# The last products of the down projection: from PSUM into the accumulator by VectorE, and one accumulating DMA for each pair where there were two

## The chip, the cores and the metric

One NeuronCore of a Trainium2 chip runs the whole program; the other cores do nothing. The metric is the device time of one execution in microseconds (us). One execution was also profiled, and every time in the sections below is from that one unless the text says otherwise.

## What is computed

A linear attention (retention) with decay feeds two mixture layers. All experts are dense: each one sees every token.

```python
# x: 1536 tokens x 512, from the retention
for e in range(8):                       # first layer, gates P from 8 Sinkhorn rounds
    h = np.maximum(x @ w1[e], 0.0)       # 512 -> 1024
    out += P[:, e:e + 1] * (h @ w2[e])   # 1024 -> 512
...
for e in range(4):                       # second layer, same shapes, gates given
    h = np.maximum(x @ w1[e], 0.0)
    out += p[:, e:e + 1] * (h @ w2[e])
```

## The kernel before

**Splitting.** A float32 product is made of three fp32r matmuls: every operand is held as a high part (a cast, on ScalarE, `..._hi`) and a low part (the original minus the high part, on VectorE through the helper `low`, L1127, `..._lo`), and TensorE adds high*high, high*low and low*high. So each weight and each hidden value passes through both engines before TensorE can use it.

**Units and pairs.** The hidden width of an expert is cut into two halves of 512, so the two layers are 16 and 8 units. A unit handles the 1536 tokens as two *pairs* (p = 0, 1) of 2 x 384 tokens. Six units are plain; 18 are *fast units* (`fast_unit`), 12 in the first layer (f = 0 to 11) and 6 in the second (f = 12 to 17). A fast unit does both matrix products with a Strassen-Winograd scheme: seven block products in place of eight. In the middle of each layer the fast units run in a hardware loop, two units to an iteration (f = 1 to 10; f = 13 to 16).

**Up projection, TensorE (`fast_up`).** The products in order are A11, S2, S3, S1, A12, A22, S4, each of 12 matmuls with 384 columns, written to one of three pairs of PSUM banks, x (banks 0, 1), y (banks 6, 7) and z (banks 2, 3). A22 goes to y, which S3 has filled before, so it waits until VectorE has added S3's result into SBUF (`sum22`, L1356, the first of the `h_summed` events). S3 in turn waits until the banks of the last down projection are empty.

**Down projection, TensorE (`fast_down_proj`).** Seven products P1, P4, P2, P5, P6, P7, P3, each for three row blocks t = 0, 1, 2, six matmuls with 256 columns in each. The results go to the gated accumulator `acc` in these ways:
- P1+P2 and then P6 (`stage_p1`, `stage_u2`): ScalarE multiplies by the gate and writes `stage1` in SBUF; an accumulating DMA issued by GpSimd (POOL) adds `stage1` to the pair's three upper row blocks of `acc` (`add_stage1`, L675).
- P5 and P7 (`add_wy` L1441, `add_u3` L1449): VectorE adds them straight from PSUM to the three lower row blocks.
- P3, the last product (`zy_down`, half of two banks): ScalarE writes `stage2` (`stage_last`, L980), and a second accumulating DMA adds it to the same three upper row blocks (`add_stage2`, L682), after the first has landed.

`stage1` and `stage2` lie over the SBUF of `h_hi`, so ScalarE must not write the next pair's high parts before the DMAs have landed (`a11_high`, `s_high`).

**Weights of the next unit.** Each engine runs its instructions in the order written. GpSimd's order in `fast_unit` is: four sums of w2 blocks for this unit (`w2_sum_of`, L636 to L642), the second staging DMA of the last pair, the first one of pair 0, two sums of the next w1 (L657, L659), the second DMA of pair 0, two more w1 sums (L661, L663), the first DMA of pair 1. So the w2 sums of a unit stand directly behind `add_stage1` of pair 1 of the unit before, and that DMA instruction waits for ScalarE's `stage_u2`. After the fourth w2 sum, ScalarE casts the sums (`t23_high` L952, `t41_high` L956), and then copies the S1 product out of PSUM (`copy_u4`, L899); VectorE makes the low parts (`t23_low`, `t41_low`), and the next instruction on VectorE is `sum22` (L1356), which also needs `copy_u4`.

SyncE loads the raw weights, one block of w1 and one of w2 for each unit, into the same buffer in turn.

Of the kernel before, what the change touches and what calls it, by code (L numbers as in the profile page):

```python
# [9 lines left out]
ALU = mybir.AluOpType  # L10
# [6 lines left out]
DM = HEADS * HD  # L17
# [11 lines left out]
PAIRS = SEQ // BLK  # L29
CPB = BLK // P  # L30
# [69 lines left out]
def retention_moe_moe_kernel(nc, q_t, k_t, k, v, moe_w_gate, moe_w1, moe_w2, moe2_probs, moe2_w1, moe2_w2,  # L100
# [3 lines left out]
    with ctx:  # L104
# [3 lines left out]
        def sem(name):  # L108
            return ctx.enter_context(nc.semaphore(name))
# [67 lines left out]
            h_lo = sb("h_lo", [P, 7, 2, BLK], F32R, moe)  # L177
            acc = sb("acc", [P, NSUB, DM], F32, moe)
        stage1 = staged[:, 0:CPB * DM].rearrange("p (t n) -> p t n", t=CPB)
        stage2 = staged[:, CPB * DM:2 * CPB * DM].rearrange("p (t n) -> p t n", t=CPB)  # L180
        with ExitStack() as first:

            sb("w2_gap", [P, 13312], F32, first)
# [104 lines left out]
        gate_col_ready = sem("gate_col_ready")  # L288
        p1_staged = sem("p1_staged")
        u2_staged = sem("u2_staged")  # L290
        last_staged = sem("last_staged")
        wy_added = sem("wy_added")
        u3_added = sem("u3_added")
        stage1_added = sem("stage1_added")
        stage2_added = sem("stage2_added")

        out_d = out.rearrange("(i p) n -> p i n", p=P)

# [13 lines left out]
        def downs_before(k, p):  # L312
            return PLAIN[k] * (PAIRS * 6) + 6 * p
# [7 lines left out]
        def fast_downs(f, p, product, t):  # L321
            return NDOWN * (PAIRS * f + p) + (CPB * product + t + 1)

        def is_first(f):
            return isinstance(f, int) and f == 0
# [4 lines left out]
        def row_of(p, u):  # L330
            return (CH if u < CPB else 0) + CPB * p + u % CPB
# [16 lines left out]
        def zy_down(t):  # L348

            return psum[:, 2 + t:6 + t:3, HALF:2 * HALF]  # L350
# [51 lines left out]
        def _(sp):  # L402
# [128 lines left out]

            last = 2 * (E1 + E2) - 1
            sp.wait_ge(stage1_added, 16 * PAIRS * N_FAST)
            sp.wait_ge(stage2_added, 16 * PAIRS * N_FAST)
            stores = [(0, 3), (0, 6), (1, 1), (1, 2), (1, 3), (1, 4), (1, 5)]
            for p, n in stores:
                sp.wait_ge(acc_written, downs_before(last, p) + n)
# [11 lines left out]
        def _(pool):  # L549
# [115 lines left out]
            def add_stage1(f, p):  # L665

                n = PAIRS * f + p
                pool.wait_ge(acc_written, downs_before(2 if f < N_FAST_1 else L1_LAST + 1, 1) + 2 * CPB)
                pool.wait_ge(acc_scaled, 4 * CPB)
                if n > 1:  # L670
                    pool.wait_ge(stage2_added, 16 * (n - 1))
                pool.wait_ge(p1_staged, CPB * n + CPB)
                pool.wait_ge(u2_staged, CPB * n + CPB)
                rows = acc[:, row_of(p, 0):row_of(p, CPB - 1) + 1, :]
                pool.dma_start(rows, stage1, accum_op=ALU.add).then_inc(stage1_added, 16)  # L675

            def add_stage2(f, p):
                n = PAIRS * f + p
                pool.wait_ge(stage1_added, 16 * n + 16)
                pool.wait_ge(last_staged, CPB * n + CPB)  # L680
                rows = acc[:, row_of(p, 0):row_of(p, CPB - 1) + 1, :]
                pool.dma_start(rows, stage2, accum_op=ALU.add).then_inc(stage2_added, 16)  # L682

            def fast_unit(f):
                for n in range(4):
                    w2_sum_of(f, n)
                if f not in (0, N_FAST_1):
                    add_stage2(f - 1, 1)
                add_stage1(f, 0)
                w1_sum_of(f, 0)  # L690
                w1_sum_of(f, 1)
                add_stage2(f, 0)
                w1_sum_of(f, 2)
                w1_sum_of(f, 3)
                add_stage1(f, 1)

            for f in range(N_FAST_1):
                fast_unit(f)
            add_stage2(N_FAST_1 - 1, 1)
            for n in range(CH, 2 * CH):  # L700
                sums_low(n)
            for f in range(N_FAST_1, N_FAST):
                fast_unit(f)
            add_stage2(N_FAST - 1, 1)


        @block.scalar
        def _(act):
# [136 lines left out]
            def unit(k, p, x2=None, first=False, after_fast=None):  # L845
                for half in range(2):
                    hidden_copy(k, p, 0, half, U_P1)
                if first:
                    split_w1_high(0, 1)
                for half in range(2):  # L850
                    hidden_copy(k, p, 1, half, U_U2)
                if first:
                    sums_high(CH - 2)
                    first_w2_high(0)
                if x2 is not None:
                    x2_high(x2)
                for half in range(2):
                    hidden_copy(k, p, 3, half, U_U4)
                if first:
                    first_w2_high(1)  # L860
                if after_fast is not None:

                    act.wait_ge(stage1_added, 16 * PAIRS * after_fast)
                    act.wait_ge(stage2_added, 16 * PAIRS * after_fast)
                for half in range(2):
                    act.wait_ge(summed, sums_before(k, p) + (half + 1))
                    hidden_high(2 + half, 1, ups(half, U_U4))
                    act.wait_ge(up_done, ups_before(k, p) + (2 * 4 + half + 1))
                    hidden_high(half, 1, up_psum(ON_X, half))
                if first:  # L870
                    sums_high(CH - 1)
                    logits_to_sbuf(0)
                if x2 is not None:
                    sums_high(x2)
                for half in range(2):
                    act.wait_ge(summed, sums_before(k, p) + (2 + half + 1))
                    hidden_high(half, 0, ups(half, U_P1))
                for half in range(2):
                    act.wait_ge(summed, sums_before(k, p) + (4 + half + 1))
                    hidden_high(2 + half, 0, ups(half, U_U2))  # L880
# [37 lines left out]
                nc.scalar.activation(h_hi[:, H_A12, :, :], x_pair, ACT.Relu).then_inc(fast_h_hi[H_A12], 1)  # L918

            def s_high(f, p, m):  # L920
                if m == H_S1 and not (is_first(f) and p == 0):

                    act.wait_ge(stage2_added, 16 * (PAIRS * f + p))
                act.wait_ge(h_mixed, 4 * (PAIRS * f + p) + {H_S1: 1, H_S2: 2, H_S3: 3, H_S4: 4}[m])
                nc.scalar.copy(h_hi[:, m, :, :], h_raw[:, m, :, :]).then_inc(fast_h_hi[m], 1)  # L925

# [44 lines left out]
                act.wait_ge(fast_down, fast_downs(f, p, D_P6, t))  # L971
                nc.scalar.mul(stage1[:, t, HALF:DM], x_down(t), gate_col[:, row:row + 1]).then_inc(u2_staged, 1)  # L972

            def stage_last(f, p, t):
                row = row_of(p, t)
                act.wait_ge(fast_down, fast_downs(f, p, D_P3, t))
                if t == 0:

                    act.wait_ge(u3_added, CPB * (PAIRS * f + p) + CPB)
                nc.scalar.mul(stage2[:, t, :].rearrange("p (m n) -> p m n", m=2), zy_down(t),  # L980
                              gate_col[:, row:row + 1]).then_inc(last_staged, 1)

            def fast_unit(k, f, gate, col):
                if not is_first(f):

                    act.wait_ge(last_staged, PAIRS * CPB * f)
                copy_p1(k, 0, 0)
                copy_p1(k, 0, 1)
                gate_column(gate, col)
# [18 lines left out]
                stage_u2(f, 0, 0)  # L1008
                stage_u2(f, 0, 1)
                stage_u2(f, 0, 2)  # L1010
                stage_last(f, 0, 0)
                stage_last(f, 0, 1)
                copy_p1(k, 1, 0)
                stage_last(f, 0, 2)
                copy_p1(k, 1, 1)
                copy_u2(k, 1)
                w1_high(k, f, W_A11)
# [19 lines left out]
                stage_u2(f, 1, 0)  # L1037
                stage_u2(f, 1, 1)
                stage_u2(f, 1, 2)
                stage_last(f, 1, 0)  # L1040
                stage_last(f, 1, 1)
                stage_last(f, 1, 2)

            unit(0, 0, first=True)
            logits_to_sbuf(1)
# [39 lines left out]
        def _(dve):  # L1085
# [358 lines left out]
            def add_u3(f, p, t, gate, col):  # L1444
# [4 lines left out]
                nc.vector.scalar_tensor_tensor(a, x_down(t).unsqueeze(1).to_broadcast([P, 2, HALF]),  # L1449
                                               gate[:, i, bass.ds(col, 1)], a, ALU.mult, ALU.add).then_inc(u3_added, 1)  # L1450

            def fast_unit(k, f, gate, col):
                t23_low(f)
                t41_low(f)
# [19 lines left out]
                add_u3(f, 0, 0, gate, col)  # L1474
                add_u3(f, 0, 1, gate, col)
                add_u3(f, 0, 2, gate, col)
                w1_low(f, W_A11)
                sum22(k, f, 1)
                w1_low(f, W_S1)
# [19 lines left out]
                add_u3(f, 1, 0, gate, col)  # L1499
                add_u3(f, 1, 1, gate, col)  # L1500
                add_u3(f, 1, 2, gate, col)
                w1_low(f, W_S4)
                w1_low(f, W_S3)

            def after_fast(f):

                dve.wait_ge(u3_added, PAIRS * CPB * f)
                dve.wait_ge(stage1_added, 16 * PAIRS * f)
                dve.wait_ge(stage2_added, 16 * PAIRS * f)

            hidden(0, 0, first=True)
            for u in range(2 * CPB):
# [101 lines left out]
        def _(pe):  # L1614
# [120 lines left out]
            def x_read_by_fast(n, pairs):  # L1735

                if n == 0:
                    pe.wait_ge(fast_h_lo[H_A12], pairs)
                    pe.wait_ge(h_mixed, 4 * pairs)
                else:  # L1740
                    pe.wait_ge(u3_added, CPB * pairs)
                    pe.wait_ge(last_staged, CPB * pairs)

            def up(k, p, first=False, gates_out=False, x2=None):

# [86 lines left out]
            def fast_up(k, f, p):  # L1832
                n = PAIRS * f + p
                layer_starts = isinstance(f, int) and f in (0, N_FAST_1) and p == 0
                for w, x, kind, start in FAST_PRODUCTS:
# [8 lines left out]
                    if w == W_S3 and layer_starts:  # L1844
                        pe.wait_ge(acc_written, downs_before(2 if f == 0 else L1_LAST + 1, 1) + 2 * CPB)
                    elif w == W_S3:

                        pe.wait_ge(u3_added, CPB * n)
                        pe.wait_ge(last_staged, CPB * n)
                    if w == W_S1:  # L1850
                        pe.wait_ge(u2_copied, n + 1)
                    if w == W_A22:
# [142 lines left out]
```

## Time and profile before

| | |
|---|---|
| Runs | median 1512.1 us of 3 (1511.29 to 1512.64) |
| The profiled execution | 1511.9 us, span from first to last instruction 1510.2 us |
| TensorE busy | 1494.4 us, 99% of the span |
| VectorE busy | 1061.9 us, 70% |
| ScalarE busy | 759.0 us, 50% |
| GpSimd busy | 311.0 us, 21% |
| Granted TensorE clock, mean | 0.998 |
| Staging DMAs | 72 of 768 KB, 5.8 us from issue to landing |

Engines are named PE (TensorE), PEld (its weight loads), DVE (VectorE), ACT (ScalarE), POOL (GpSimd), SP (SyncE). Matmuls overlap: the durations shown for them are longer than the steps from one start to the next, and a row's "idle before" counts from the modelled end of the one before. A releaser in square brackets is what ended the idle time in front of an instruction. L12 is line 12 of the kernel. Buffers with a number are written without it: `w_sum` stands for `w1_sum` and `w2_sum`.

### The profile page before, as it was taken

What the parts mean: (1) busy time and instruction counts of PE and PEld (TensorE: products, weight loads), DVE (VectorE), ACT (ScalarE), POOL (GpSimd) and SP (SyncE); (2) the same over time, 40 slices, a digit from 0 to 9 for tenths busy, and PEclk for the clock granted to TensorE, in tenths of its full rate; (3) what the DMA queues carried; (4) which work ended last, traced back from release to release, by engine and by line L of the source; (5) the groups of instructions that cost most, each with busy time, mean ns of one, the idle gap of its engine ahead of it and who ended that gap; (6) DMA issues with size and microseconds to landing.
All of it is one profiled execution on the core that took longest, in us unless ns stands there. A gap on an engine that the chain in (4) does not pass through costs nothing.

```text
span 1510.2 us, 26452 instructions
## 1 busy us (share of the span) xinstructions
PE 1494.4 (99%) x10250; PEld 1454.3 (96%) x10250; DVE 1061.9 (70%) x1401; ACT 759.0 (50%) x1297; POOL 311.0 (21%) x261
## 2 busy tenths in 40 slices
PE   8999999999999999999999999999999998999999
PEld 8999989999999999999999999999899998999998
DVE  7756856678767776786687677576577676777763
ACT  5422324556556556555565565243455654556531
POOL 6100001312232122123122321021112211122100
PEclk9999999999999999999999999999999999999999
DMA  9100101443343343333433433300033432344321
GB/s 353 59 24 33 56 1 57 91 92 98 79 100 72 97 90 90 87 80 90 90 97 75 100 75 98 71 29 28 29 98 85 98 75 68 98 91 91 96 65 63
DMA packets 44848, 123.50 MB, mean 82 GB/s; under 512 B 3168, under 2 KB 3680, under 8 KB 44768
## 3 DMA queue, kind: packets, MB, share of 16 engines
q0 software_dynamic: 10368, 56.63, 19.0%
q1 hardware_dynamic: 34256, 65.65, 12.9%
q8 instruction: 57, 0.93, 0.2%
q14 instruction: 23, 0.19, 0.0%
q10 hardware_dynamic: 144, 0.10, 0.0%
HBM read 62.59 MB, written 3.15 MB: 44 GB/s over the span
## 4 chain that ended last, share of the span: by engine, by line
PE 93%; issue 3%; DMA 1%; POOL 1%; DVE 1%; ACT 0%; SPq 0%; POOLq 0%; DVEq 0%
PE psum L1894 12%; PE psum L1892 12%; PE psum L1890 12%; PE psum L1862 11%; PE psum L1864 11%; PE psum L1866 11%; PE psum L1806 4%; PE psum L1805 4%; PE psum L1804 4%; PE psum L1780 4%; PE psum L1782 4%; PE psum L1784 4%; DMA qt_in<-in_q_t 1%; DVE w_lo L1127 0%; PE psum L1731 0%
## 5 line engine op out<-in xcount | busy, mean ns | idle before, releaser
L1894 PE MATMUL psum<-w_hi,h_lo 128*128 128x256 f32 x1512 | 427.8, 283 | 0.0
L1892 PE MATMUL psum<-w_lo,h_hi 128*128 128x256 f32 x1512 | 427.7, 283 | 0.0
L1890 PE MATMUL psum<-w_hi,h_hi 128*128 128x256 f32 x1512 | 427.6, 283 | 0.0
L1862 PE MATMUL psum<-x_hi,w_hi 128*128 128x384 f32 x1008 | 337.7, 335 | 9.3 <-issue 7.3
L1864 PE MATMUL psum<-x_lo,w_hi 128*128 128x384 f32 x1008 | 337.4, 335 | 0.0
L1866 PE MATMUL psum<-x_hi,w_lo 128*128 128x384 f32 x1008 | 337.3, 335 | 0.0
L1894 PEld LDWEIGHTS psum<-w_hi,h_lo 128*128 128x128 f32 x1512 | 290.0, 192 | 0.0
L1892 PEld LDWEIGHTS psum<-w_lo,h_hi 128*128 128x128 f32 x1512 | 289.9, 192 | 0.0
L1890 PEld LDWEIGHTS psum<-w_hi,h_hi 128*128 128x128 f32 x1512 | 289.8, 192 | 0.0
L1127 DVE TENSOR_TENSOR w_lo<-w_raw,w_hi 128x512 fp32r<-128x512 f32 (+1 forms) x131 | 125.9, 964 | 123.6 <-ACT w_hi L934 123.4
L1862 PEld LDWEIGHTS psum<-x_hi,w_hi 128*128 128x128 f32 x1008 | 189.8, 188 | 7.6 <-issue 7.5
L1864 PEld LDWEIGHTS psum<-x_lo,w_hi 128*128 128x128 f32 x1008 | 189.8, 188 | 2.6 <-issue 2.5
L1866 PEld LDWEIGHTS psum<-x_hi,w_lo 128*128 128x128 f32 x1008 | 189.7, 188 | 0.0
L675 POOL DMA_DIRECT2D acc<-staged x36 | 31.8, 883 | 755.6 <-ACT staged L972 439.3
L1127 DVE TENSOR_TENSOR w_lo<-w_sum,w_hi 128x512 fp32r<-128x512 f32 (+1 forms) x102 | 109.8, 1105 | 99.6 <-ACT w_hi L952 98.5
L1127 DVE TENSOR_TENSOR h_lo<-h_raw,h_hi 128x768 fp32r<-128x768 f32 x144 | 135.9, 954 | 9.0 <-ACT h_hi L925 4.6
L925 ACT CAST h_hi<-h_raw 128x768 fp32r<-128x768 f32 x144 | 118.3, 835 | 43.3 <-DVE h_raw L1388 27.4
L980 ACT ACTIVATE staged<-psum,gate_col 128x512 f32<-128x512 f32 x108 | 68.6, 687 | 96.2 <-DVE acc L1449 96.2
L840 ACT COPY h_raw<-psum 128x384 f32<-128x384 f32 x72 | 34.4, 480 | 158.6 <-PE psum L1784 158.5
L1780 PE MATMUL psum<-x_hi,w_hi 128*128 128x384 f32 x336 | 112.8, 336 | 0.0
L1784 PE MATMUL psum<-x_hi,w_lo 128*128 128x384 f32 x336 | 112.4, 334 | 0.0
L1782 PE MATMUL psum<-x_lo,w_hi 128*128 128x384 f32 x336 | 112.3, 334 | 0.0
(157 smaller groups left out, 2430.9 us busy)
## 6 DMA issues: line engine op xcount, KB each, us to landing
acc<-staged POOLq DMA_DIRECT2D x72, 768.0 KB, 5.8
w_raw<-in_moe_w SPq DMA_DIRECT2D x46, 1024.0 KB, 5.1
kt_in<-in_k_t SPq DMA_DIRECT2D x12, 256.0 KB, 6.5
qt_in<-in_q_t SPq DMA_DIRECT2D x12, 256.0 KB, 8.2
v_in<-in_v SPq DMA_DIRECT2D x12, 256.0 KB, 8.5
k_in<-in_k SPq DMA_DIRECT2D x10, 256.0 KB, 8.9
out<-acc SPq DMA_DIRECT2D x2, 768.0 KB, 3.6
out<-acc SPq DMA_DIRECT2D x5, 256.0 KB, 2.0
```

Source lines behind the costliest of these rows:

```text
L925: nc.scalar.copy(h_hi[:, m, :, :], h_raw[:, m, :, :]).then_inc(fast_h_hi[m], 1)
L980: nc.scalar.mul(stage2[:, t, :].rearrange("p (m n) -> p m n", m=2), zy_down(t), gate_col[:, row:row + 1]).then_inc(last_staged, 1)
L1127: return nc.vector.tensor_tensor(out, raw, high.bitcast(F32), ALU.subtract)
L1780: nc.tensor.matmul(o, w1_hi[:, w, kc, fs], x_hi[:, x, kc, at], start=start and kc == 0, stop=False, skip_group_check=True)
L1782: nc.tensor.matmul(o, w1_hi[:, w, kc, fs], x_lo[:, x, kc, at], start=False, stop=False, skip_group_check=True)
L1784: last = nc.tensor.matmul(o, w1_lo[:, w, kc, fs], x_hi[:, x, kc, at], start=False, stop=kc == 1, skip_group_check=True)
L1862: nc.tensor.matmul(o, w1_hi[:, w, kc, fs], x_hi[:, x, kc, at], start=start and kc == 0, stop=False, skip_group_check=True)
L1864: nc.tensor.matmul(o, w1_hi[:, w, kc, fs], x_lo[:, x, kc, at], start=False, stop=False, skip_group_check=True)
L1866: last = nc.tensor.matmul(o, w1_lo[:, w, kc, fs], x_hi[:, x, kc, at], start=False, stop=kc == 1, skip_group_check=True)
L1890: nc.tensor.matmul(o, h_hi[:, h, kc, rows], w2_hi[:, v, kc, :], start=product in (D_P1, D_P4) and kc == 0, stop=False, skip_group_check=True)
L1892: nc.tensor.matmul(o, h_hi[:, h, kc, rows], w2_lo[:, v, kc, :], start=False, stop=False, skip_group_check=True)
L1894: last = nc.tensor.matmul(o, h_lo[:, h, kc, rows], w2_hi[:, v, kc, :], start=False, stop=kc == 1, skip_group_check=True)
```

## The change

`stage_last` and `add_stage2` go, and with them 108 ScalarE instructions and 36 DMAs. VectorE gets `add_zy`, 108 instructions, three behind the three `add_u3` of each pair; each multiplies two half banks of PSUM by the gate and adds them to a row block of `acc`. The accumulating DMA of the pair adds to the same row blocks, so the two must not overlap: the DMA now waits for the pair's three `add_zy`, and `add_zy` waits for the DMA of the pair before that one. The semaphore `zy_added` takes the place of `last_staged` everywhere.

```diff
@@ gpsimd
             def add_stage1(f, p):
                 n = PAIRS * f + p
...
-                if n > 1:
-                    pool.wait_ge(stage2_added, 16 * (n - 1))
                 pool.wait_ge(p1_staged, CPB * n + CPB)
                 pool.wait_ge(u2_staged, CPB * n + CPB)
+                pool.wait_ge(zy_added, CPB * n + CPB)
                 rows = acc[:, row_of(p, 0):row_of(p, CPB - 1) + 1, :]
                 pool.dma_start(rows, stage1, accum_op=ALU.add).then_inc(stage1_added, 16)
-
-            def add_stage2(f, p):
-                n = PAIRS * f + p
-                pool.wait_ge(stage1_added, 16 * n + 16)
-                pool.wait_ge(last_staged, CPB * n + CPB)
-                rows = acc[:, row_of(p, 0):row_of(p, CPB - 1) + 1, :]
-                pool.dma_start(rows, stage2, accum_op=ALU.add).then_inc(stage2_added, 16)
 
             def fast_unit(f):
                 for n in range(4):
                     w2_sum_of(f, n)
-                if f not in (0, N_FAST_1):
-                    add_stage2(f - 1, 1)
                 add_stage1(f, 0)
                 w1_sum_of(f, 0)
                 w1_sum_of(f, 1)
-                add_stage2(f, 0)
                 w1_sum_of(f, 2)
                 w1_sum_of(f, 3)
                 add_stage1(f, 1)
@@ scalar
             def s_high(f, p, m):
-                if m == H_S1 and not (is_first(f) and p == 0):
-
-                    act.wait_ge(stage2_added, 16 * (PAIRS * f + p))
...
             def fast_unit(k, f, gate, col):
                 if not is_first(f):
 
-                    act.wait_ge(last_staged, PAIRS * CPB * f)
+                    act.wait_ge(zy_added, PAIRS * CPB * f)
...
-                stage_last(f, 0, 0)
-                stage_last(f, 0, 1)
                 copy_p1(k, 1, 0)
-                stage_last(f, 0, 2)
@@ vector
+            def add_zy(f, p, t, gate, col):
+                i = row_of(p, t)
+                dve.wait_ge(fast_down, fast_downs(f, p, D_P3, t))
+                if isinstance(f, int) and f in (0, N_FAST_1):
+                    dve.wait_ge(acc_written, downs_before(2 if f == 0 else L1_LAST + 1, p) + (t + 1))
+                    dve.wait_ge(acc_scaled, 4 * CPB)
+                else:
+                    dve.wait_ge(stage1_added, 16 * (PAIRS * f + p - 1))
+                a = acc[:, i, :].rearrange("p (m n) -> p m n", m=2)
+                nc.vector.scalar_tensor_tensor(a, zy_down(t), gate[:, i, bass.ds(col, 1)], a,
+                                               ALU.mult, ALU.add).then_inc(zy_added, 1)
...
                 add_u3(f, 1, 2, gate, col)
+                add_zy(f, 1, 0, gate, col)
+                add_zy(f, 1, 1, gate, col)
+                add_zy(f, 1, 2, gate, col)
                 w1_low(f, W_S4)
                 w1_low(f, W_S3)
@@ tensor, fast_up
                     elif w == W_S3:
 
                         pe.wait_ge(u3_added, CPB * n)
-                        pe.wait_ge(last_staged, CPB * n)
+                        pe.wait_ge(zy_added, CPB * n)
```

GpSimd's queue where one fast unit ends and the next begins, before the change (the two w1 sums, the first staging DMA of pair 1, the four w2 sums of the next unit, the second staging DMA of pair 1):

```order
L661 TENSOR_TENSOR w_sum<-w_raw 128x512
L663 TENSOR_TENSOR w_sum<-w_raw,w_sum 128x512
L675 DMA acc<-staged 128x1536
L636 TENSOR_TENSOR w_sum<-w_raw 128x512
L638 TENSOR_TENSOR w_sum<-w_raw 128x512
L640 TENSOR_TENSOR w_sum<-w_sum,w_raw 128x512
L642 TENSOR_TENSOR w_sum<-w_raw,w_sum 128x512
L682 DMA acc<-staged 128x1536
L675 DMA acc<-staged 128x1536
```

The same place after the change (line numbers are three or more lower):

```order
L658 TENSOR_TENSOR w_sum<-w_raw 128x512
L660 TENSOR_TENSOR w_sum<-w_raw,w_sum 128x512
L671 DMA acc<-staged 128x1536
L633 TENSOR_TENSOR w_sum<-w_raw 128x512
L635 TENSOR_TENSOR w_sum<-w_raw 128x512
L637 TENSOR_TENSOR w_sum<-w_sum,w_raw 128x512
L639 TENSOR_TENSOR w_sum<-w_raw,w_sum 128x512
L671 DMA acc<-staged 128x1536
```

The second DMA is gone, and the first still stands ahead of the four w2 sums; what it waits for is changed from ScalarE's last `stage_u2` to VectorE's last `add_zy`.

VectorE's queue at the end of pair 1, before the change (the last `add_wy`, the three `add_u3`, the low parts of S4 and S3 of the next w1, and then the next unit's `t23_low` and `t41_low`; ISA and branch rows are waits and the loop's turn):

```order
L1441 SCALAR_TENSOR_TENSOR acc<-psum,gate,acc 128x512
L1449 SCALAR_TENSOR_TENSOR acc<-psum,gate,acc 128x512 x3
L1127 TENSOR_TENSOR w_lo<-w_sum,w_hi 128x512 x2
L1558 UNCONDITIONAL_BRANCH
L1558 ISA
L1127 TENSOR_TENSOR w_lo<-w_sum,w_hi 128x1024 x2
```

The same place after the change (L1414 is `add_u3`, L1426 `add_zy`, L1092 `low`, L1321 `sum22`):

```order
L1406 SCALAR_TENSOR_TENSOR acc<-psum,gate,acc 128x512
L1414 SCALAR_TENSOR_TENSOR acc<-psum,gate,acc 128x512 x3
L1426 SCALAR_TENSOR_TENSOR acc<-psum,gate,acc 128x512 x3
L1092 TENSOR_TENSOR w_lo<-w_sum,w_hi 128x512 x2
L1540 UNCONDITIONAL_BRANCH
L1540 ISA
L1092 TENSOR_TENSOR w_lo<-w_sum,w_hi 128x1024 x2
L1318 ISA
L1319 ISA
L1321 TENSOR_TENSOR h_raw<-psum,h_raw 128x768
```

Three instructions have come in between the last `add_u3` and the two low parts of w1.

## Rows read from the trace of the kernel before

**Rows 1.** The page, part 1: busy us, share of the span, instructions.

```profile
PE 1494.4 (99%) x10250; PEld 1454.3 (96%) x10250; DVE 1061.9 (70%) x1401; ACT 759.0 (50%) x1297; POOL 311.0 (21%) x261
```

**Rows 2.** Waits of TensorE over the span: us in total, times, longest.

```profile
PE psum L1862 <- issue: 7.3, 1, 7.3
PE psum L1862 <- DVE h_raw L1356: 1.9, 2, 1.0
```

**Rows 3.** Timeline of TensorE, f = 5 to f = 6: start us, duration us.

```profile
593.73 0.28 PE L1894 MATMUL psum<-w_hi,h_lo 128*128 128x256 f32 x1
593.85 0.34 PE L1862 MATMUL psum<-x_hi,w_hi 128*128 128x384 f32 x1
...
604.26 0.33 PE L1862 MATMUL psum<-x_hi,w_hi 128*128 128x384 f32 x1
```

**Rows 4.** Timeline of GpSimd at the same place.

```profile
590.78 0.90 POOL L675 DMA_DIRECT2D acc<-staged  x1 [19.94 <-PE psum L1894]
591.38 1.62 POOL L636 TENSOR_TENSOR w_sum<-w_raw 128x512 f32<-128x512 f32 x1
...
596.50 1.29 POOL L642 TENSOR_TENSOR w_sum<-w_raw,w_sum 128x512 f32<-128x512 f32 x1
```

**Rows 5.** Timeline of ScalarE at the same place.

```profile
589.73 0.47 ACT L972 ACTIVATE staged<-psum,gate_col 128x256 f32<-128x256 f32 x1 [0.25 <-PE psum L1894]
...
595.10 0.48 ACT L891 COPY h_raw<-psum 128x384 f32<-128x384 f32 x1 [0.33 <-PE psum L1866]
...
598.91 1.05 ACT L952 CAST w_hi<-w_sum 128x1024 fp32r<-128x1024 f32 x1
```

**Rows 6.** Timeline of VectorE at the same place.

```profile
589.51 0.68 DVE L1127 TENSOR_TENSOR w_lo<-w_sum,w_hi 128x512 fp32r<-128x512 f32 x1
...
590.77 2.06 DVE L1449 SCALAR_TENSOR_TENSOR acc<-psum,gate,acc 128x512 f32<-128x512 f32 x3
592.74 2.52 DVE L1127 TENSOR_TENSOR w_lo<-w_sum,w_hi 128x512 fp32r<-128x512 f32 x2
...
603.00 0.96 DVE L1356 TENSOR_TENSOR h_raw<-psum,h_raw 128x768 f32<-128x768 f32 x1 [0.64 <-ACT h_raw L899]
```

**Rows 7.** Form and durations of line 1449 (ns min/median/max).

```profile
L1449 DVE SCALAR_TENSOR_TENSOR acc<-psum,gate,acc x108: 739/746/753, 264.0 to 1443.8; 128x512 f32<-128x512 f32 x108
```

**Rows 8.** Timelines of the second layer's first fast unit, f = 12.

```profile
1085.08 1.29 POOL L642 TENSOR_TENSOR w_sum<-w_raw,w_sum 128x512 f32<-128x512 f32 x1
...
1086.40 1.05 ACT L952 CAST w_hi<-w_sum 128x1024 fp32r<-128x1024 f32 x1 [1.95 <-POOL w_sum L642]
...
1089.76 0.95 DVE L1356 TENSOR_TENSOR h_raw<-psum,h_raw 128x768 f32<-128x768 f32 x1
...
1090.86 0.41 PE L1862 MATMUL psum<-x_hi,w_hi 128*128 128x384 f32 x1 [1.00 <-DVE h_raw L1356]
```

**Rows 9.** Timeline of GpSimd, first layer's first fast unit, f = 0.

```profile
238.16 1.29 POOL L636 TENSOR_TENSOR w_sum<-w_raw 128x512 f32<-128x512 f32 x1 [64.58 <-DMA w_raw<-in_moe_w]
...
242.24 1.29 POOL L642 TENSOR_TENSOR w_sum<-w_raw,w_sum 128x512 f32<-128x512 f32 x1
```

**Rows 10.** Timelines inside unit f = 6, from pair 0 to pair 1.

```profile
620.45 0.86 POOL L675 DMA_DIRECT2D acc<-staged  x1 [21.85 <-ACT staged L972]
...
626.63 0.88 POOL L682 DMA_DIRECT2D acc<-staged  x1 [2.63 <-DMA acc<-staged]
...
632.42 0.62 ACT L934 CAST w_hi<-w_raw 128x512 fp32r<-128x512 f32 x1
...
634.66 0.84 ACT L906 ACTIVATE h_hi<-h_raw 128x768 fp32r<-128x768 f32 x1
```

**Rows 11.** Windows: length, then busy (x) of PE, PEld, DVE, ACT, POOL, granted clock, DMA.

```profile
1262.00:1264.00 2.00, 0.00 (x0) 0.29 (x1) 0.00 (x0) 0.00 (x0) 1.16 (x2) 0.50 0.03 8
1266.00:1268.00 2.00, 1.92 (x7) 1.92 (x7) 0.00 (x0) 0.00 (x0) 0.00 (x0) 0.50 1.02 203
1090.00:1093.00 3.00, 2.14 (x12) 2.17 (x13) 3.00 (x4) 2.25 (x3) 0.00 (x0) 1.00 0.00 0
```

More of the change, by code:

```diff
@@ L179, in retention_moe_moe_kernel @@
         stage1 = staged[:, 0:CPB * DM].rearrange("p (t n) -> p t n", t=CPB)
-        stage2 = staged[:, CPB * DM:2 * CPB * DM].rearrange("p (t n) -> p t n", t=CPB)
         with ExitStack() as first:
@@ L290, in retention_moe_moe_kernel @@
         u2_staged = sem("u2_staged")
-        last_staged = sem("last_staged")
+        zy_added = sem("zy_added")
         wy_added = sem("wy_added")
@@ L294, in retention_moe_moe_kernel @@
         stage1_added = sem("stage1_added")
-        stage2_added = sem("stage2_added")
         out_d = out.rearrange("(i p) n -> p i n", p=P)
@@ L533, in _ @@
             sp.wait_ge(stage1_added, 16 * PAIRS * N_FAST)
-            sp.wait_ge(stage2_added, 16 * PAIRS * N_FAST)
             stores = [(0, 3), (0, 6), (1, 1), (1, 2), (1, 3), (1, 4), (1, 5)]
@@ L698, in _ @@
                 fast_unit(f)
-            add_stage2(N_FAST_1 - 1, 1)
             for n in range(CH, 2 * CH):
@@ L703, in _ @@
                 fast_unit(f)
-            add_stage2(N_FAST - 1, 1)
         @block.scalar
@@ L863, in unit @@
                     act.wait_ge(stage1_added, 16 * PAIRS * after_fast)
-                    act.wait_ge(stage2_added, 16 * PAIRS * after_fast)
                 for half in range(2):
@@ L972, in stage_u2 @@
                 nc.scalar.mul(stage1[:, t, HALF:DM], x_down(t), gate_col[:, row:row + 1]).then_inc(u2_staged, 1)
[L974 to L981, printed above, removed]
             def fast_unit(k, f, gate, col):
                 if not is_first(f):
-                    act.wait_ge(last_staged, PAIRS * CPB * f)
+                    act.wait_ge(zy_added, PAIRS * CPB * f)
                 copy_p1(k, 0, 0)
@@ L1039, in fast_unit @@
                 stage_u2(f, 1, 2)
-                stage_last(f, 1, 0)
-                stage_last(f, 1, 1)
-                stage_last(f, 1, 2)
             unit(0, 0, first=True)
@@ L1476, in fast_unit @@
                 add_u3(f, 0, 2, gate, col)
+                add_zy(f, 0, 0, gate, col)
+                add_zy(f, 0, 1, gate, col)
+                add_zy(f, 0, 2, gate, col)
                 w1_low(f, W_A11)
@@ L1508, in after_fast @@
                 dve.wait_ge(stage1_added, 16 * PAIRS * f)
-                dve.wait_ge(stage2_added, 16 * PAIRS * f)
             hidden(0, 0, first=True)
@@ L1741, in x_read_by_fast @@
                     pe.wait_ge(u3_added, CPB * pairs)
-                    pe.wait_ge(last_staged, CPB * pairs)
+                    pe.wait_ge(zy_added, CPB * pairs)
             def up(k, p, first=False, gates_out=False, x2=None):
```

## The prediction

> **What bounds the kernel now.** I read the page's busy shares first: TensorE is busy 99% of the span, VectorE 70% [rows 1]. Then TensorE's waits: it waits twice for VectorE, 1.9 us in all, both at `sum22`, and once for 7.3 us with "issue" as releaser, that is for nothing which the profile shows [rows 2]. So in the 18 fast units TensorE hardly ever waits. Two things follow. Work taken from ScalarE or from the DMAs cannot be paid back in time, since nobody on the path waits for them; what is left to gain is some 9 us. And what counts is only how much slack stands between each new or later instruction and the matmul that needs it. So I went on to the timelines of one turn from unit to unit (f = 5 to f = 6), engine by engine.
>
> There TensorE issues the last matmul of the down projection at 593.73 and starts the next unit at 593.85; the first matmul of A22 goes at 604.26, with no idle time before it [rows 3]. Up to there are 60 matmuls, so 0.1735 us each and 2.08 for a product. A22 needs `sum22`, which VectorE starts at 603.00, as soon as `copy_u4` lets it [rows 6].
>
> How late may the w2 sums be before A22 is late? The first fast unit of the second layer shows it, because there the sums were late: the fourth ended at 1085.08 + 1.29 = 1086.37, ScalarE's cast began at 1086.40, `sum22` at 1089.76, and A22 went at 1090.86 after 1.00 us of idle [rows 8]. The path from the fourth sum to A22 is 1090.86 - 1086.37 = 4.49 us. In the turn to f = 6 the fourth sum ends at 596.50 + 1.29 = 597.79 [rows 4]; it could end at 604.26 - 4.49 = 599.77. **The slack is 1.98 us.** Today ScalarE begins the cast only at 598.91, when it is through with its copies [rows 5]; that is where the slack sits.
>
> **The change, part by part.**
>
> *Three `stage_last` fewer on ScalarE and 36 DMAs fewer.* ScalarE's copies for TensorE start when TensorE is done, not when ScalarE is: the copy at 595.10 waited 0.33 us for a matmul [rows 5]. Worth 0.
>
> *Three `add_zy` more on VectorE.* The nearest row is `add_u3`: same engine, same operation, 128x512, PSUM in and `acc` in and out, 746 ns [rows 7], and three in a row take 2.06 us, so one each 0.66 us [rows 6]. The last `add_zy` needs the last matmul of P3, whose modelled end is 593.73 + 0.28 = 594.01 [rows 3]; from VectorE's own queue it comes after three `add_u3` (from 590.77) and two `add_zy`, at 590.77 + 5 x 0.66 = 594.07, allow 594.1. It ends at 594.1 + 0.75 = 594.85. 108 of them are 81 us, which brings VectorE to 1143 us, 74% of the new span: no bound. TensorE wants the banks for S3 at 593.85 + 2 x 2.08 = 598.0, 3.1 us after. The low parts of S4 and S3 behind it take 0.68 each alone [rows 6] or 2.52 together beside GpSimd [rows 6]; they end between 596.1 and 597.4, before 598.0. ScalarE's first copy waits for `zy_added` now, but began at 595.10 anyway [rows 5]. All of that is hidden, by TensorE's A11 and S2 products; without that cover it would cost up to 2.1 us each time.
>
> *The staging DMA waits for `add_zy`.* Here is the cost. It waited for the last `stage_u2`, which ended at 589.73 + 0.47 = 590.20 [rows 5]; now it waits for 594.85, **4.65 us later**. Queued behind it on GpSimd are the four w2 sums of the next unit, the first of which started at 591.38, 1.18 us after the staging [rows 4, 5]. So the first sum starts at 594.85 + 1.18 = 596.03. From the first start to the last end the four take 597.79 - 591.38 = 6.41 us behind a DMA [rows 4] and 242.24 + 1.29 - 238.16 = 5.37 us where none is in flight [rows 9]. The DMA stays ahead of them, so I take 6.41: the fourth ends at 602.44, the slack of 1.98 is used up, and A22 goes at 602.44 + 4.49 = 606.93. **TensorE is late by 4.65 - 1.98 = 2.67 us at each such turn.** VectorE runs on from `sum22` just as late as TensorE does, so the rest of the unit keeps its distances; nothing is made up, and nothing is lost twice.
>
> *How often.* There are 18 fast units; the two first of a layer (f = 0, 12) have no fast unit before them, which leaves 16 turns. At one of them TensorE stands still anyway: the 7.3 us of "issue", between f = 14 and f = 15, where the window from 1262 to 1264 has no matmul [rows 2, 11]. The sums are hidden there. 15 x 2.67 = 40 us.
>
> *Pair 0.* The DMA at 620.45 moves by the same 4.65 us to 625.1, and w1 sums start behind it [rows 10]. But the second DMA, which waited 2.63 us for the first to land at 626.63, is gone, so the last two sums come under 1.5 us later than today; the first cast that reads a sum is at 632.42 [rows 10]. The DMA lands 5.8 us after its issue (the page's table), at 630.9, and `a11_high`, which must wait for it, is at 634.66 [rows 10]. Worth 0.
>
> *The ends of the layers.* The one DMA lands before the second did; nothing on TensorE waited for it [rows 2]. Worth 0.
>
> **The sum.** 1511.9 (the profiled execution) + 40 = 1552 us; its time is 0.2 below the runs' median of 1512.1, so 1552 against that too, 2.6% slower. Bounds of the two unknowns: with sums as fast as in f = 0, the delay is 2.67 - 1.04 = 1.63 us, 15 times 24 us: 1536. With GpSimd and VectorE in each other's way, see below, 1571.
>
> **Rivals.**
>
> *The two engines collide (0.08).* Right behind the last `add_zy` VectorE makes the low parts of S4 and S3, in the moment in which GpSimd issues the DMA and begins the sums. Beside sums the pair took 2.52 us, alone one takes 0.68 [rows 6], so one of the two engines gives way when both run. If it is GpSimd, and it stands until both are done, that is 0.60 + 0.68 = 1.28 us more per turn: 15 x 3.95 = 59, so 1571. Against it: in today's rows it is VectorE that is stretched most. The Trainium skill (SBUF — State Buffer, "SBUF: two separate sides") has these engines share a port pair under an exclusive lock, so that whoever comes second blocks until the other's instruction is done; by that rule the stretch would be whole instructions on either side, and this trace's 2.52 us agrees for VectorE.
>
> *TensorE's clock falls in the waits (0.10).* The one long gap took the granted clock to 0.50, the level of 1.2 GHz: 0.50 at 1262 to 1264 after 3 us without a matmul, and still at 1266 to 1268, where 7 matmuls of 384 columns fit into 2 us and not 11 or 12 [rows 11]. The waits of 1.00 us left it at 1.00, 2.4 GHz (1090 to 1093) [rows 11]. Waits of 2.5 us lie between. Each fall costs at least the 1 us lost in such a window and, if the level lasts the 6 us between those two windows, 3 us: 15 to 45 us more, 1567 to 1597. I hold it less likely than not, as the gaps are nearer to the short ones. The Trainium skill (TensorE: Matmul & The Clock Gate, "The HAM clock gate") says that half rate is the idle state and activity releases it; by that rule 15 new idle stretches are a danger, and the trace agrees for its one long gap.
>
> *Hidden after all (0.06).* If ScalarE's order, not the sums, set the cast at 598.91 with more room than I think, or the sums did not wait for the DMA instruction, the delay would vanish: 1512. Against it speak the two waits of 1.00 us in f = 0 and 12 [rows 2, 8], where the sums were late by less.
>
> *Faster (0.04).* The code wait of 7.3 us falls together with the transfers of a turn; with one DMA in place of two it could go, and the 1 us lost at half clock with it: 1511.9 - 8.3 = 1504. That decides only if a turn's delay is under 8.3 / 15 = 0.55 us, so if the slack is over 4 us.
>
> **The numbers.** Forecast 0.72, for 1552, its own range 1536 to 1566. With the collision the range 1535 to 1571 leaves out 0.2. A measurement of this kernel tells 0.2% (3 us) from no change. Slower by more: 0.72 + 0.08 + 0.10 = 0.90; within: 0.06; faster: 0.04.
>
> **What the profile after would show.** Right: TensorE's waits list `sum22` about 17 times, some 2.5 us at the longest, near 40 us in all; GpSimd's DMA is released by VectorE's `add_zy`, about 0.6 us after its end, the first sum 1.2 us after it; ScalarE's cast of the sums waits for GpSimd's fourth sum in 17 units; `add_zy` takes 0.75 us. Wrong: the cast still follows ScalarE's copy of S2 without waiting, or TensorE waits at S3 (for the banks or for the low part of S3) or at P1, or the granted clock shows 0.5 inside the units.

## The result and the profile after

The changed kernel takes 1541.2 us (median of 4 runs, 1539.95 to 1543.93) against 1511.7 for the kernel before: a ratio of 1.0196, 95% interval 1.0183 to 1.0209. It is 29.5 us slower. The profiled execution took 1543.9 us, its span 1542.0.

The page after, part 1 (as in [rows 1]) and two groups of part 5:

```profile
PE 1502.6 (97%) x10250; PEld 1457.8 (95%) x10250; DVE 1115.1 (72%) x1509; ACT 692.2 (45%) x1189; POOL 274.3 (18%) x225
...
L1844 PE MATMUL psum<-x_hi,w_hi 128*128 128x384 f32 x1008 | 340.8, 338 | 34.2 <-DVE h_raw L1321 29.5
...
L671 POOL DMA_DIRECT2D acc<-staged x36 | 32.8, 910 | 879.2 <-DVE acc L1426 879.2
```

Work went from ScalarE (759 to 692 us) to VectorE (1062 to 1115), and neither is busy for more than 72% of the span. What is new is the idle time in front of TensorE's matmuls. Its waits, where [rows 2] has 7.3 and 1.9:

```profile
PE psum L1844 <- DVE h_raw L1321: 29.5, 17, 2.0
PE psum L1844 <- issue: 4.7, 1, 4.7
```

Seventeen waits for `sum22` (now L1321), of which two, as before, are in the first units of the layers; so 15 are new. ScalarE shows what they hang on:

```profile
ACT w_hi L932 <- POOL w_sum L639: 45.9, 17, 3.0
```

The cast of the w2 sums waits for GpSimd's fourth sum, 17 times. Before, it came behind ScalarE's own copies [rows 5]. The whole chain stands in the timelines of the turn from f = 5 to f = 6, GpSimd first, then VectorE, ScalarE and TensorE (the counterparts of [rows 3 to 6]):

```profile
605.62 0.89 POOL L671 DMA_DIRECT2D acc<-staged  x1 [23.00 <-DVE acc L1426]
606.23 1.60 POOL L633 TENSOR_TENSOR w_sum<-w_raw 128x512 f32<-128x512 f32 x1
607.91 1.29 POOL L635 TENSOR_TENSOR w_sum<-w_raw 128x512 f32<-128x512 f32 x1
...
610.64 1.29 POOL L639 TENSOR_TENSOR w_sum<-w_raw,w_sum 128x512 f32<-128x512 f32 x1
```

```profile
602.95 2.10 DVE L1426 SCALAR_TENSOR_TENSOR acc<-psum,gate,acc 128x512 f32<-128x512 f32 x3
604.96 1.28 DVE L1092 TENSOR_TENSOR w_lo<-w_sum,w_hi 128x512 fp32r<-128x512 f32 x2
...
615.38 0.96 DVE L1321 TENSOR_TENSOR h_raw<-psum,h_raw 128x768 f32<-128x768 f32 x1
```

```profile
605.23 0.48 ACT L874 COPY h_raw<-psum 128x384 f32<-128x384 f32 x1 [4.89 <-PE psum L1848]
...
611.97 1.05 ACT L932 CAST w_hi<-w_sum 128x1024 fp32r<-128x1024 f32 x1 [2.81 <-POOL w_sum L639]
```

```profile
603.98 0.34 PE L1844 MATMUL psum<-x_hi,w_hi 128*128 128x384 f32 x1
...
614.22 0.34 PE L1848 MATMUL psum<-x_hi,w_lo 128*128 128x384 f32 x1
616.39 0.44 PE L1844 MATMUL psum<-x_hi,w_hi 128*128 128x384 f32 x1 [1.84 <-DVE h_raw L1321]
616.67 0.33 PE L1846 MATMUL psum<-x_lo,w_hi 128*128 128x384 f32 x1
```

Follow one number after another. `add_zy` ends at 602.95 + 2.10 = 605.05; the DMA is issued at 605.62, the first sum starts at 606.23, the fourth ends at 611.93, the cast starts at 611.97, `sum22` at 615.38, and A22 goes at 616.39, where it was due one step of 0.17 us behind the matmul before it, at 614.22 + 0.17 = 614.39: 2.00 us late. The matmul after it comes at 616.67, another 0.11 us later than one step. So a turn costs 2.11 us, 0.28 more than the row's idle time, and 15 turns cost 15 x 2.11 = 31.7 us. The starts of all matmuls, each against its counterpart in the kernel before, agree: every turn adds 2.0 to 2.3 us, but for one that is told below.

The code wait (so I call the one wait with "issue" as releaser, between f = 14 and f = 15; packets of the queue for instructions fall into it, but the profile names no releaser) has shrunk from 7.3 to 4.7 us. Counted from the same matmul starts only 1.1 us of that come back, since more of the work behind the wait runs at half clock. TensorE goes on at 1292.1 in the changed kernel and at 1266.1 before. Two windows from 1.9 us behind that, after and before (columns as in [rows 11], so the clock is the third number from the end):

```profile
1294.00:1298.00 4.00, 4.00 (x14) 4.00 (x14) 0.00 (x0) 1.08 (x3) 0.96 (x1) 0.50 0.00 0
1268.00:1270.00 2.00, 2.00 (x11) 2.00 (x10) 0.00 (x0) 0.91 (x3) 0.00 (x0) 0.82 0.24 46
```

Once, near 1237, the clock also fell behind a turn, which cost 1.7 us more. With 0.5 us gained before the first fast unit, 31.7 + 1.7 - 1.1 - 0.5 = 31.8 us is the whole difference between the two spans, 1542.0 - 1510.2. The profiled execution is the slowest of the four; the median is 2.7 us below it.

### The profile page after: what moved, and what is told of

Same layout as the page of the kernel before. It is cut to its first block, busy times and chain, and to the rows that moved or that the text cites. A ratio compares the mean times of both kernels' runs of the same rounds, so it can differ in the third digit from the quotient of the medians.

```text
span 1542.0 us, 26487 instructions
## 1 busy us (share of the span) xinstructions
PE 1502.6 (97%) x10250; PEld 1457.8 (95%) x10250; DVE 1115.1 (72%) x1509; ACT 692.2 (45%) x1189; POOL 274.3 (18%) x225
## 4 chain that ended last, share of the span: by engine, by line
PE 82%; POOL 6%; DVE 5%; issue 5%; ACT 1%; DMA 1%; POOLq 0%; SPq 0%; DVEq 0%
PE psum L1876 11%; PE psum L1874 11%; PE psum L1872 11%; PE psum L1844 8%; PE psum L1846 8%; PE psum L1848 8%; PE psum L1786 4%; PE psum L1788 4%; PE psum L1787 4%; PE psum L1762 3%; PE psum L1766 3%; PE psum L1764 3%; DVE w_lo L1092 3%; POOL w_sum L633 2%; POOL w_sum L639 1%
## 5 line engine op out<-in xcount | busy, mean ns | idle before, releaser
L1844 PE MATMUL psum<-x_hi,w_hi 128*128 128x384 f32 x1008 | 340.8, 338 | 34.2 <-DVE h_raw L1321 29.5
L1092 DVE TENSOR_TENSOR w_lo<-w_raw,w_hi 128x512 fp32r<-128x512 f32 (+1 forms) x131 | 125.0, 957 | 84.8 <-ACT w_hi L914 84.5
L1092 DVE TENSOR_TENSOR w_lo<-w_sum,w_hi 128x512 fp32r<-128x512 f32 (+1 forms) x102 | 90.2, 914 | 129.5 <-ACT w_hi L932 128.4
L1092 DVE TENSOR_TENSOR h_lo<-h_raw,h_hi 128x768 fp32r<-128x768 f32 x144 | 136.1, 956 | 8.6 <-ACT h_hi L905 4.5
L1786 PE MATMUL psum<-w_hi,h_hi 128*128 128x512 f32 x284 | 110.8, 390 | 0.0
```

The costliest lines, as they stand in the source:

```text
L1092: return nc.vector.tensor_tensor(out, raw, high.bitcast(F32), ALU.subtract)
L1786: nc.tensor.matmul(o, h_hi[:, h_slot(f, b), f % 2, rows], w2_hi_rows[:, f, :], start=(n == 0), stop=False)
L1844: nc.tensor.matmul(o, w1_hi[:, w, kc, fs], x_hi[:, x, kc, at], start=start and kc == 0, stop=False, skip_group_check=True)
```

## The experiments

Each ratio is to the kernel before, run on the same chip (median 1512.0 or 1512.2 us). Line numbers differ by a few from kernel to kernel.

**The sums first.** On the changed kernel, GpSimd's order alone is altered (the last pair of each layer has its DMA behind the layer's units):

```diff
             def fast_unit(f):
                 for n in range(4):
                     w2_sum_of(f, n)
+                if f not in (0, N_FAST_1):
+                    add_stage1(f - 1, 1)
                 add_stage1(f, 0)
...
                 w1_sum_of(f, 3)
-                add_stage1(f, 1)
```

> The changed kernel with one move on GpSimd: the staging DMA of pair 1 stands behind the four w2 sums of the next unit, not ahead of them. Theory of the queue (the loss comes only from the w2 sums standing behind a DMA that waits for add_zy): the sums start some 4 us earlier, sum22 is no longer late, TensorE's waits at sum22 fall from 29.5 us back to about 2, and the time is that of the kernel before, 1512 us, between 1508 and 1516. Rival (108 more instructions load VectorE's queue, or TensorE waits for zy_added itself): the time stays at 1535 to 1541.

Measured: 1518.4 us, ratio 1.0041 (1.0027 to 1.0055). 23 of the 29.5 us are gone with VectorE's new work still in place, so the queue made most of the loss. But 6.4 us are left, 2.4 over the range that I had given. TensorE's waits:

```profile
PE psum L1847 <- ACT h_raw L877: 3.8, 15, 0.3
PE psum L1847 <- DVE h_raw L1324: 2.1, 2, 1.1
```

The waits for `sum22` are back at 2.1. In their place stand 15 short ones for ScalarE's copy of the first product (0.25 + 0.28 us each, 8 us in all, of which the code wait gives 1.7 back). The timelines of ScalarE and VectorE at one turn (TensorE begins the unit at 596.80):

```profile
598.77 0.86 ACT L877 COPY h_raw<-psum 128x384 f32<-128x384 f32 x2 [5.62 <-DVE acc L1429]
```

```profile
590.93 1.84 DVE L1095 TENSOR_TENSOR h_lo<-h_raw,h_hi 128x768 fp32r<-128x768 f32 x1
...
596.59 2.05 DVE L1429 SCALAR_TENSOR_TENSOR acc<-psum,gate,acc 128x512 f32<-128x512 f32 x3
```

`add_zy` ends at 598.64, 1.84 us after the turn, where it was 605.05 - 603.98 = 1.07 in the changed kernel; ScalarE's wait for `zy_added` at the head of the unit, which ends the idle time in the row, holds its copies up. And one subtraction of VectorE took 1.84 us where one of the same form takes 0.96 (at 589.39).

**One sum first.** The same with the DMA behind the first sum:

```diff
                 for n in range(4):
+                    if n == 1 and f not in (0, N_FAST_1):
+                        add_stage1(f - 1, 1)
                     w2_sum_of(f, n)
```

> The changed kernel with the staging DMA of pair 1 behind the first w2 sum of the next unit. Theory of the queue: one sum fewer behind the DMA takes 1.36 us off the 1.97 us by which TensorE is late at a turn, 0.6 us is left, 15 times 9 us: 1521 us (1517 to 1525), longest wait at sum22 about 0.5 us apart from the first units. Rival (VectorE's load): no change from 1541.

Measured: 1533.3 us, ratio 1.0140 (1.0124 to 1.0155), outside both. The direction is right, the size is not. TensorE waits 13.9 us for `sum22` and also the 3.8 us for ScalarE's copy. The first sum delays VectorE here as well, by 0.8 us; so although one sum fewer saves 1.36 us, the idle time at `sum22` fell only by 1.0 (to 0.8 us in each of 15 turns, from 1.84), and the copies cost 0.25 + 0.28 us again. A turn costs (0.8 + 0.28) + (0.25 + 0.28) = 1.6 us, 15 of them 24 us, and the code wait gives 2.6 back: 21 us, as measured.

**The wait alone.** On the kernel before, with nothing moved to VectorE and both DMAs:

```diff
             def add_stage1(f, p):
...
                 pool.wait_ge(u2_staged, CPB * n + CPB)
+                pool.wait_ge(last_staged, CPB * n + CPB)
```

> The kernel before, with nothing but one wait more: GpSimd's first staging DMA also waits for the last stage_last of the pair. VectorE does not get any work, and both DMAs stay. Theory of the queue: the last stage_last of pair 1 ended at 594.76 where add_zy ends at 594.85, so the loss is that of the change, 1538 to 1543 us. Rival (VectorE's load makes the loss): 1512.

Measured: 1575.1 us, ratio 1.0422 (1.0406 to 1.0438). The rival is out: without any new work on VectorE, the wait makes a loss. But it is twice what I had expected, 63 us. At each of the 15 turns TensorE is idle for 2.1 us at `sum22`, 32 us in all:

```profile
PE psum L1863 <- DVE h_raw L1357: 33.8, 17, 2.2
```

The rest has several parts. ScalarE's own `stage_last` is late, its copy of the first product with it (weight loads waited 4.1 us for L892), and TensorE loses 0.28 us there and 0.28 at `sum22` beyond the idle time: 2.66 us a turn. Behind some of the waits TensorE's clock fell. The first window holds the end of a wait, the second follows it:

```profile
622.00:624.00 2.00, 0.80 (x4) 0.80 (x5) 2.00 (x4) 1.81 (x3) 0.00 (x0) 1.00 0.99 197
624.00:626.00 2.00, 2.00 (x8) 2.00 (x8) 1.47 (x2) 0.86 (x2) 0.00 (x0) 0.50 0.01 0
```

At 0.50 of the clock (1.2 GHz in place of 2.4) 8 matmuls go in 2 us. Such turns cost 4.2 us, and there are 7 of them: 8 x 2.66 + 7 x 4.2 = 51 us. Of the 61.1 us between the profiled spans another 7 are lost around the ends of the two layers, where TensorE waits for low parts of the hidden values and for `acc`, and some 6 in small waits inside the units; 2 come back at the code wait.

**The removed work left out.** The kernel before without `stage_last` and `add_stage2`, and nothing for them. It leaves out what the product P3 adds to the upper rows, so it is a probe and no solution; TensorE still makes every matmul:

```diff
-                stage_last(f, 0, 0)
-                stage_last(f, 0, 1)
...
-                if f not in (0, N_FAST_1):
-                    add_stage2(f - 1, 1)
```

> The kernel before without stage_last and without the second staging DMA: it leaves out the product P3 for the upper rows of the fast units. 108 ScalarE instructions and 36 DMAs fewer, and nothing in their place. Theory (they are hidden behind TensorE): 1512, within 3 us. Rival (the removed work is worth time that the change also gains and the queue eats): 1505 or less.

Measured: 1511.8 us, ratio 0.9997 (0.9988 to 1.0006). 108 ScalarE instructions and 36 DMAs of 768 KB are worth nothing here: from f = 0 to f = 14 each matmul of the fast units comes 0.3 us to 0.1 us before its counterpart, a distance that no turn widens.

**ScalarE free of the wait.** The kernel with the sums first, and

```diff
                 if not is_first(f):
-                    act.wait_ge(zy_added, PAIRS * CPB * f)
+                    act.wait_ge(u2_staged, PAIRS * CPB * f)
```

> The kernel with the sums first, and ScalarE's wait at the head of a unit is for its own u2_staged, not for VectorE's zy_added. Theory: what was left of the loss in the kernel with the sums first (6.4 us) is ScalarE's first copy, which waited for add_zy and made TensorE's S2 late by 0.4 us at 15 turns. The copy starts with TensorE's A11 again, and the time falls to 1512 (1509 to 1514). Rival (the rest is due to the DMA's landing or to VectorE itself): it stays at 1518.

Measured: 1509.6 us, ratio 0.9982 (0.9972 to 0.9991), so the theory holds, and this kernel is 2.6 us faster than the one before. All of VectorE's new work is in it, and the stretched subtraction too. TensorE's waits:

```profile
PE psum L1847 <- issue: 4.5, 1, 4.5
PE psum L1847 <- DVE h_raw L1324: 2.0, 2, 1.1
```

No turn is late. Just ahead of the code wait, at 1255, each matmul starts 0.1 us after its counterpart in the kernel before; past it, at 1320, and to the end, 2.4 us ahead of it. So the whole gain lies at the code wait, which is 2.8 us shorter, and not in the change. That wait is 4.2 to 4.7 us in all nine kernels other than the one before, the slower ones among them; what sets its length was not tried. A shorter one need not pay: with the removed work left out it is 4.5 us, but a second wait of 1.3 us and half clock follow, and nothing is gained.

**The first sum later.** The kernel with the sums first, ScalarE's wait left, and the first sum waiting for P7:

```diff
-                    pool.wait_ge(fast_down, fast_downs(f - 1, 1, (D_P5, D_P7, D_P6, D_P4)[n], CPB - 1))
+                    pool.wait_ge(fast_down, fast_downs(f - 1, 1, (D_P7, D_P7, D_P6, D_P4)[n], CPB - 1))
```

> The kernel with the sums first, ScalarE's wait as in the change; only the first w2 sum waits for the same product as the second (P7 in place of P5). Theory: add_zy ended 0.8 us late there because GpSimd's first sum ran beside VectorE's subtractions of two SBUF operands (two of them took 1.84 us together where one and the wait for it were due) and held them up; 1.2 us later VectorE works on PSUM operands and is not held. Then add_zy ends 1.0 us after the turn again, ScalarE's copy is in time, and the time is 1512 (1509 to 1514). Rival (nothing to do with that sum): 1518.

Measured: 1514.5 us, ratio 1.0015 (1.0006 to 1.0024), just over the range. The waits for ScalarE's copy are gone, as expected: `add_zy` (594.67 + 2.10) ends before the copy could start, and the copy waits for TensorE alone. The subtraction that was stretched has its usual length:

```profile
589.84 0.95 DVE L1095 TENSOR_TENSOR h_lo<-h_raw,h_hi 128x768 fp32r<-128x768 f32 x1
```

So the stretch was caused by the sum beside it. But a new wait stands there, for the low part of S3, in 7 turns, every second one:

```profile
PE psum L1847 <- DVE w_lo L1095: 2.7, 7, 0.4
```

```profile
596.69 3.49 DVE L1095 TENSOR_TENSOR w_lo<-w_sum,w_hi 128x512 fp32r<-128x512 f32 x2
```

```profile
598.01 1.62 POOL L639 TENSOR_TENSOR w_sum<-w_raw,w_sum 128x512 f32<-128x512 f32 x1
```

The four sums now run without a pause from 593.89 and meet the two subtractions behind `add_zy`, which take 3.49 us in place of 1.28. (At the turns without the wait they take 2.38, as at 537.23.)

**Both.** The two edits together.

> Both edits, sums first with the later first sum, and ScalarE's wait for its own staging. If either edit alone is enough, this is the same as they are, 1512 (1509 to 1514), and not faster than the kernel before by more than what the code wait at one turn varies between kernels (7.3 us there, 4.6 us here). Rival: a remnant stays, 1515 to 1518.

Measured: 1513.9 us, ratio 1.0011 (1.0002 to 1.0020), between the two: the wait for S3 is in it as in the one before (2.7 us, 7 times). The two edits don't add up: once ScalarE is free, the later sum only costs time.

**The low parts first.** On the changed kernel:

```diff
                 add_u3(f, 1, 2, gate, col)
+                w1_low(f, W_S4)
+                w1_low(f, W_S3)
                 add_zy(f, 1, 0, gate, col)
                 add_zy(f, 1, 1, gate, col)
                 add_zy(f, 1, 2, gate, col)
-                w1_low(f, W_S4)
-                w1_low(f, W_S3)
```

> The changed kernel, with VectorE's low parts of S4 and S3 ahead of pair 1's three add_zy, not behind them. add_zy ends 1.2 us later, and the DMA and the sums with it. Theory of the queue: TensorE is 2.0 + 1.2 = 3.2 us late at 15 turns, 48 us: 1560 at full clock; if its clock falls in each of these waits, as it did in some of the waits of 2.2 us with the wait alone, up to 26 us more, 1586. Rival (VectorE's load matters, not its order): no change, 1541. The first sum also shows why it takes 1.60 us: if still so with no subtraction of VectorE beside it, the DMA issued just ahead of it is the cause, else it falls to 1.29.

Measured: 1573.1 us, ratio 1.0406 (1.0389 to 1.0423), 32 us slower than the change with the same instructions in another order. That refutes VectorE's load as the cause. TensorE waited 34.5 us for `sum22` and 8.3 for ScalarE's copy; less the 2 of the first units that is 41 us of idle time or 2.7 a turn, and with 0.28 us more for each of the two waits 3.3, where my sum had 3.2. At 8 turns the clock fell behind the wait, and they cost 4.8 us; the mean clock went down to 0.990. And the first sum, with VectorE at rest beside it from 614.65 to 622.67:

```profile
612.59 2.06 DVE L1426 SCALAR_TENSOR_TENSOR acc<-psum,gate,acc 128x512 f32<-128x512 f32 x3
622.67 2.36 DVE L1092 TENSOR_TENSOR w_lo<-w_sum,w_hi 128x1024 fp32r<-128x1024 f32 x2 [8.02 <-ACT w_hi L932]
```

```profile
615.22 0.90 POOL L671 DMA_DIRECT2D acc<-staged  x1 [24.05 <-DVE acc L1426]
615.83 1.61 POOL L633 TENSOR_TENSOR w_sum<-w_raw 128x512 f32<-128x512 f32 x1
```

It takes 1.61 behind the DMA's issue, whose own 0.90 us reach 0.3 us into it, and the next three take 1.29.

## Why the prediction was right, and by how much it missed

The forecast was 1552, the result 1541.2: a loss of 40 was expected and 29.5 measured. The mechanism held at every step; one term was too large.

- **What bounds the kernel, and the slack.** Right. The path from the fourth sum to A22, 4.49 us from [rows 8], is 616.39 - 611.93 = 4.46 after.
- **The delay of the DMA.** Right. `add_zy` takes 0.75 us and ends 1.07 us after the turn (1.00 forecast), and the first sum starts 606.23 - 605.05 = 1.18 us later, as in [rows 4, 5].
- **The four sums.** The term that was mis-sized. I took 6.41 us, since the same DMA stands ahead of them; they take 611.93 - 606.23 = 5.70. Only the first is long because of the DMA. In the kernel before the next two were long too, and they ran beside VectorE's two subtractions (592.74 to 595.26 [rows 6]):

```profile
593.09 1.63 POOL L638 TENSOR_TENSOR w_sum<-w_raw 128x512 f32<-128x512 f32 x1
594.80 1.62 POOL L640 TENSOR_TENSOR w_sum<-w_sum,w_raw 128x512 f32<-128x512 f32 x1
```

  So did the fourth sum at 598.01 in the kernel with the first sum later (1.62 us). After the change the subtractions are over when the sums begin, and the pair takes 1.28 where it took 2.52. With 5.70 the sum gives 2.67 - 0.71 = 1.96 us a turn, and 2.00 was measured. 15 x 0.7 = 10.5 us is this term; the 0.11 us that the matmul behind each wait adds, 1.7 us in all, was not in the sum.
- **How often.** Right: 15 new waits, and none where TensorE stands still for code.
- **Work hidden at a price of nothing.** Right for VectorE's new work, for the removed ScalarE work and for the DMAs: the kernel that leaves the last two out, and the one that keeps VectorE's work at 1509.6 us, show it. (VectorE's busy time rose by 53 us and not by 81: three adds in a row take 2.1 us and not 3 x 0.75, and the subtractions behind them got shorter.) That ScalarE's first copy would not wait was right for this kernel, but the cover was thin: 0.8 us more was enough to make it wait, with the sums first.
- **The rivals.** The collision, as priced, did not come: GpSimd's sums were not held up by it. The engines do collide in other orders of the program, the kernel before among them, and then VectorE loses most: 1.2 us on a pair of subtractions there, against 0.3 us on each of two sums. The clock stayed at 1.00 in 14 of the 15 waits of the profiled execution; after one, near 1237, it fell, though four waits as long or longer left it up. A fall costs 1.5 to 1.7 us, where I had allowed 1 to 3. That nearly all waits left the clock up was in part luck, since waits only 0.3 us longer, in two other kernels, were followed by a fall in half of the turns. The code wait did shrink, where I had it unchanged or gone; that gave 1.1 us in the profiled execution and is a small part of the miss.

## What to carry to other kernels

On an engine that runs in order, a wait is paid by everything that is queued behind it, so before a wait is moved to a later event, ask what stands behind it and who needs that. Here an instruction whose own time mattered little, a staging DMA, held back the next unit's weights; issued behind them, 2.7 us after the turn in place of 1.6, it harmed nobody. And ask what else waits for the late event: with ScalarE's wait moved as well, the same work ran free. When a loss is found, compare the engines' orders before their loads: the four orders of one set of instructions measured here on VectorE and GpSimd take 1518, 1533, 1541 and 1573 us.

## What the runs showed that I had not expected

- GpSimd and VectorE hold each other up. A subtraction of VectorE on two SBUF operands (0.95 us alone), begun at 590.93 beside a sum of GpSimd that ran from 590.66 to 591.96, ended at 592.77, 0.81 after the sum's end. Three adds with one operand in PSUM took 2.10 us beside sums (594.67, with the first sum later) and 2.05 to 2.10 elsewhere: they are not held up. The Trainium skill (SBUF — State Buffer, "SBUF: two separate sides") has a rule for it: the two engines share a pair of ports, and of a VectorE operation with two SBUF inputs and a GpSimd one that reads SBUF, the one that starts first keeps the pair for its whole length while the other stands still. This trace agrees for VectorE as the one that waits. GpSimd's sums lost 0.3 us when they started while a subtraction was on its way (593.09 and 594.80 in the kernel before).
- TensorE's granted clock fell behind some waits and not behind others. In the changed kernel the window with a wait of 1.84 us and the next both read 1.00, and so it was at 14 of 15 turns; behind the wait of 1.93 us at 1236.6 it fell (0.50 from 1237 to 1240):

```profile
614.00:617.00 3.00, 1.16 (x7) 0.84 (x6) 3.00 (x5) 2.81 (x5) 0.00 (x0) 1.00 0.00 0
617.00:620.00 3.00, 3.00 (x20) 3.00 (x19) 2.87 (x4) 1.27 (x3) 0.00 (x0) 1.00 0.00 0
```

  Where the waits were 2.1 to 2.4 us long (the wait alone, and the low parts first), 7 and 8 of the 15 turns were followed by a stretch at 0.50, 1.2 GHz, which cost 1.5 to 1.6 us each, 11 and 12 us in all: as much again as the idle time of five turns. Length alone doesn't decide it: with the wait alone, waits of 2.10 us stand on either side. What decides it was not tried.
- The same four sums take 5.37 us with no DMA ahead of them, 5.70 behind a DMA, and 6.41 behind a DMA and beside VectorE's subtractions.
